# Laying w3 out transposed on the host and giving VectorE four of the x^T copies

**Trace summary.** The page is one execution under the profiler, slowest core; times in us unless marked ns, Lnnn a source line. Parts: engine busy times, 40 slices in busy tenths (PEclk is TensorE's granted clock), DMA queues, the critical chain, the costliest instruction groups (busy, mean ns, idle before and its releaser), DMA issues.

```text
span 1208.6 us, 20525 instructions
## 1 busy us (share of the span) xinstructions
PE 1163.4 (96%) x6960; PEld 999.7 (83%) x6960; DVE 462.9 (38%) x1006; ACT 496.7 (41%) x951; POOL 467.3 (39%) x544
## 2 busy tenths in 40 slices
PE   5999999999899799999999999999959999999998
PEld 4677677676697598989898998989859999898997
DVE  6777777777356421212121211212123131231211
ACT  4677676766551242334333333333342122231211
POOL 4766667664120244546464645555441000000000
PEclk9999999999999899999999999999979999999999
DMA  5332433421423534333333242324230201112000
GB/s 176 107 129 99 140 120 130 140 84 51 131 73 122 200 121 167 101 131 113 117 116 130 100 141 87 138 95 129 95 121 1 79 12 67 41 37 78 9 18 27
DMA packets 57234, 120.11 MB, mean 99 GB/s; under 512 B 10032, under 2 KB 18224, under 8 KB 57200
## 3 DMA queue, kind: packets, MB, share of 16 engines
q1 hardware_dynamic: 50400, 97.64, 23.7%
q0 software_dynamic: 6800, 22.03, 5.6%
HBM read 97.89 MB, written 21.76 MB: 99 GB/s over the span
## 4 chain that ended last, share of the span: by engine, by line
PE 64%; DVE 1%; DMA 1%; ACT 0%; issue 0%; SPq 0%; POOLq 0%; DVEq 0%; ACTq 0%
PE ps L1189 18%; PE ps L1201 18%; PE ps L1237 17%; PE ps L1251 8%; PE ps L1169 2%; PE ps L1212 1%; DMA k_w_raw<-y_scratch 0%; DVE e_w_lo L1368 0%; DMA y_scratch<-e_y_sb,e_dest 0%; DVE e_xT_lo L1362 0%; DVE k_w_raw L1389 0%; DVE e_xT_lo L1395 0%; SPq L1086 0%; ACT e_w_hi L1265 0%; ACT k_w_raw L1311 0%
## 5 line engine op out<-in xcount | busy, mean ns | idle before, releaser
L1120 POOL TENSOR_TENSOR e_w_lo<-k_w_raw,e_w_hi 128x512 fp32r<-128x512 f32 (+1 forms) x97 | 160.2, 1667 | 70.3 <-ACT e_w_hi L1265 69.4
L1189 PE MATMUL ps<-e_xT_hi,e_w_hi 128*128 128x312 f32 x512 | 157.8, 308 | 0.2 <-issue 0.2
L1189 PE MATMUL ps<-e_xT_lo,e_w_hi 128*128 128x312 f32 x512 | 157.4, 307 | 0.0
L1189 PE MATMUL ps<-e_xT_hi,e_w_lo 128*128 128x312 f32 x512 | 157.3, 307 | 0.0
L1377 DVE SCALAR_TENSOR_TENSOR e_hT_lo<-ps,e_hT_hi 128x312 fp32r<-128x312 f32 x128 | 61.8, 483 | 195.9 <-ACT e_hT_hi L1286 195.9
L504 DVE TENSOR_REDUCE neg_max<-ps 128x1 f32<-128x576 f32 x144 | 109.0, 757 | 63.6 <-PE ps L330 59.3
L1237 PE MATMUL ps<-e_xT_hi,e_w_hi 128*128 128x384 f32 x384 | 129.2, 337 | 1.6 <-DVE e_xT_lo L1395 1.6
L1237 PE MATMUL ps<-e_xT_hi,e_w_lo 128*128 128x384 f32 x384 | 129.0, 336 | 0.0
L1237 PE MATMUL ps<-e_xT_lo,e_w_hi 128*128 128x384 f32 x384 | 129.0, 336 | 0.0
L1201 PE MATMUL ps<-e_w_hi,e_hT_hi 128*128 128x512 f32 (+1 forms) x320 | 128.5, 402 | 0.0
L1201 PE MATMUL ps<-e_w_hi,e_hT_lo 128*128 128x512 f32 (+1 forms) x320 | 125.2, 391 | 0.0
(11 more groups left out here) (206 smaller groups left out, 2326.7 us busy)
## 6 DMA issues: line engine op xcount, KB each, us to landing
k_w_raw<-in_moe_w SPq DMA_DIRECT2D x18, 2048.0 KB, 8.4
a_q_raw<-in_q SPq DMA_DIRECT2D x15, 640.0 KB, 4.5
a_k_raw<-in_k SPq DMA_DIRECT2D x15, 576.0 KB, 5.6
k_w_raw<-y_scratch SPq DMA_DIRECT2D x10, 768.0 KB, 5.5
v_sb<-in_v SPq DMA_DIRECT2D x16, 352.0 KB, 2.8
k_raw<-x_scratch SPq DMA_DIRECT2D x18, 256.0 KB, 2.7
out<-e_x_rows SPq DMA_DIRECT2D x18, 256.0 KB, 2.0
x_scratch<-e_x_rows SPq DMA_DIRECT2D x16, 256.0 KB, 2.3
```

What stands on the lines that cost most here:

```text
L1120: nc.gpsimd.tensor_tensor(lo[:, c, :], raw[:, c, :], as_f32(hi[:, c, :]), ALU.subtract).then_inc(lo_sem, 1)
L1189: last = nc.tensor.matmul(ps[:, 2 * (f % 2) + half, 0:HALF], w[:, c, f * P:(f + 1) * P], x[:, c, cols], start=(c == 0 and r == 0), stop=(c ...
```

**Old kernel.**

| | us |
|---|---|
| time, median of three runs | 1210.99 (1210.58 to 1211.58) |
| profiled execution: time, span | 1210.36, 1208.6 |
| TensorE matmul busy | 1163.4 (96%) |
| VectorE, ScalarE, GpSimd busy | 462.9, 496.7, 467.3 |
| TensorE busy between 321 and 352 us (logits' stage) | 31.00 of 31.00, granted clock 0.96 |
| VectorE, ScalarE, GpSimd busy there | 12.62, 22.91, 11.99 |
| TensorE busy between 316 and 321 us | 1.47, granted clock 0.92 |
| TensorE busy between 305 and 316 us (attention) | 9.16 of 11.00, granted clock 1.00 |
| TensorE busy between 352 and 372 us | 20.00, granted clock 1.00 |
| first and last matmul of w3 x w_out begin at | 352.5, 406.6 |

**Computes.**

```python
# attention: 4 x 8 heads, 576 x 64; its output is x, 2304 x 512
scores = scale * np.matmul(q, k.transpose(0, 1, 3, 2))
thresh = np.max(scores, axis=-1, keepdims=True) - tau
...
# mixture of experts: w1 8 x 512 x 1024, w2 8 x 1024 x 512
logits = x @ w_gate
noise_scale = np.log1p(np.exp(x @ w_noise))
noisy_logits = logits + noise_scale * noise
top2 = np.argpartition(-noisy_logits, 2, axis=1)[:, :2]
...
        h = np.maximum(x[mask] @ w1[e], 0.0)
        out[mask] += top2_w[mask, k, None] * (h @ w2[e])
# gated part: w3 1024 x 1024, w_out 1024 x 512
a = x @ w1
b = x @ w2
h = a * b @ w3
return (h @ w_out).astype(np.float32)
```

**Change tried.** The host passes `moe2_w3` transposed, and it is loaded as before into a tile that now holds w3^T. TensorE's 64 transposes of w3 are gone; ScalarE and VectorE read w3^T from SBUF instead of PSUM. The copies of x^T of the tiles 2, 6, 10 and 14 are VectorE's, behind its copy of the logits of the tile before; the other 14 stay ScalarE's. Each engine has a semaphore of its own for them.

```diff
-                sp.dma_start(keep.w3_nat[:, bass.ds(i, 1), :], w3.rearrange("(i p) j -> i p j", p=P)[
+                sp.dma_start(keep.w3T_raw[:, bass.ds(i, 1), :], w3.rearrange("(i p) j -> i p j", p=P)[
...
+        def on_dve(n):
+            return n % 4 == 2
+
+        def copied(n):
+            before = sum(on_dve(i) == on_dve(n) for i in range(n))
+            return (xT_by_dve if on_dve(n) else xT_by_act), before + 1
...
         def _(pe):
-            def transpose_w3(n):
-
-                jc, i0 = n // 2, 4 * (n % 2)
-                if n >= 2:
-                    pe.wait_ge(w3_lo, n - 1)
-                for a in range(4):
-                    last = nc.tensor.transpose(ps[:, 6 + n % 2, a * P:(a + 1) * P],
-                                               w3_nat[:, i0 + a, jc * P:(jc + 1) * P], ident[:])
-                last.then_inc(w3T_done, 1)
-
             def transpose_x(n):
                 pe.wait_ge(x_loaded[n % XB], 16 * (n // XB) + 16)
                 if n >= 2:
-                    pe.wait_ge(xT_copied, n - 1)
+                    pe.wait_ge(*copied(n - 2))
...
             def logits(n):
-                pe.wait_ge(xT_copied, n + 1)
+                pe.wait_ge(*copied(n))
...
             for n in range(TT):
                 transpose_x(n)
-                if n < NT3:
-                    transpose_w3(n)
                 if n >= 1:
                     logits(n - 1)
...
         def _(act):
             for n in range(TT):
-                act.wait_ge(xT_done, n + 1)
-                if n >= 2:
-                    act.wait_ge(logit_done, n - 1)
-                nc.scalar.activation(xT[n % 2], ps[:, n % 2, :].rearrange("p (c t) -> p c t", c=DC), ACT.Copy).then_inc(xT_copied, 1)
+                if not on_dve(n):
+                    act.wait_ge(xT_done, n + 1)
+                    if n >= 2:
+                        act.wait_ge(logit_done, n - 1)
+                    nc.scalar.activation(xT[n % 2], ps[:, n % 2, :].rearrange("p (c t) -> p c t", c=DC), ACT.Copy)\
+                        .then_inc(xT_by_act, 1)
                 if n < NT3:
                     jc, i0 = n // 2, 4 * (n % 2)
-                    act.wait_ge(w3T_done, n + 1)
-                    nc.scalar.activation(w3T_hi[:, jc, i0 * P:(i0 + 4) * P], ps[:, 6 + n % 2, :], ACT.Copy).then_inc(w3_hi, 1)
+                    cols = slice(i0 * P, (i0 + 4) * P)
+                    nc.scalar.activation(w3T_hi[:, jc, cols], w3T_raw[:, jc, cols], ACT.Copy).then_inc(w3_hi, 1)
...
                     nc.vector.tensor_copy(logit[:, n - 1, :], ps[:, 2 + (n - 1) % 2, 0:2 * NE]).then_inc(logit_copied, 1)
+                if on_dve(n):
+                    dve.wait_ge(xT_done, n + 1)
+                    nc.vector.tensor_copy(xT[n % 2], ps[:, n % 2, :].rearrange("p (c t) -> p c t", c=DC)).then_inc(xT_by_dve, 1)
...
-                    nc.vector.tensor_tensor(w3T_lo[:, jc, cols], ps[:, 6 + n % 2, :], as_f32(w3T_hi[:, jc, cols]),
+                    nc.vector.tensor_tensor(w3T_lo[:, jc, cols], w3T_raw[:, jc, cols], as_f32(w3T_hi[:, jc, cols]),
...
+    out["moe2_w3"] = inputs["moe2_w3"].T
```

More of the change, by code:

```diff
@@ L599, in routing @@
         logit = m.sb("r_logit", [P, TT, 2 * NE])
-        wr, noise_sb, w3_nat, wo_nat = keep.wr, keep.noise, keep.w3_nat, keep.w2_raw
+        wr, noise_sb, w3T_raw, wo_nat = keep.wr, keep.noise, keep.w3T_raw, keep.w2_raw
         w3T_hi = m.sb("r_w3T_hi", [P, FC, DFF], F32R)
@@ L634, in routing @@
         tri_step = m.sem("r_tri_step")
-        w3T_done = m.sem("r_w3T_done")
         w3_hi = m.sem("r_w3_hi")
@@ L640, in routing @@
         xT_done = m.sem("r_xT_done")
-        xT_copied = m.sem("r_xT_copied")
+        xT_by_act = m.sem("r_xT_by_act")
+        xT_by_dve = m.sem("r_xT_by_dve")
         logit_done = m.sem("r_logit_done")
@@ L1474, in build @@
             with ExitStack() as inner:
-                keep.w3_nat = inner.enter_context(nc.sbuf_tensor("r_w3_nat", [P, FC, DFF], F32))
+                keep.w3T_raw = inner.enter_context(nc.sbuf_tensor("r_w3T_raw", [P, FC, DFF], F32))
                 keep.wr = inner.enter_context(nc.sbuf_tensor("r_wr", [P, DC, LW], F32))
```

**Estimate beforehand.** TensorE, busy without a gap, was taken to bound the logits' stage: groups of four tiles fall from 6.95 to 5.8 us, 1.15 us each, 4.6 us over sixteen tiles, for 1206.4 us; predicted 1206.5 us, range 1204.3 to 1209.2 us.

**Outcome.** The edit hardly moved the run time (-0.33%).

| | before | changed |
|---|---|---|
| time, median of eight runs, us | 1210.60 (1209.73 to 1211.85) | 1206.80 (1205.70 to 1207.92) |
| ratio to before | | 0.9967 (95%: 0.9956 to 0.9978) |
| profiled execution: span, us | 1208.6 | 1205.1 |
| TensorE matmul busy, us | 1163.4 | 1158.0 |
| first x transpose, first matmul of w3 x w_out, us | 320.51, 352.52 | 320.53, 349.80 |

The kernel is 3.8 us faster by the medians (2.7 to 5.3 us by the interval). In the two traces the logits' stage is 2.74 us shorter. The next fence is the timeline of the changed kernel from one tile's x transposes to those of the tile two later, around a copy of x^T on VectorE; columns as in the earlier trace rows, which its lines answer to.

A forecast was written before the change was run, and what follows sets the result against it.

The forecast's parts named there:

- The cause of the gain: Logits' stage, where TensorE is busy without a gap: removing w3's transposes takes 16 x 0.44 = 7.0 us off its path.
- The main cause of what is missing: Logits' stage: VectorE's copy of x^T stands behind its logits copy of the tile before, so TensorE waits about 0.6 us.
- The price of the wait: Logits' stage: about 0.6 us of TensorE waiting per group of four tiles, making 5.2 + 0.6 = 5.8 us against 6.95 us.
- it just fits: ScalarE in the logits' stage: 5.6 us of copies and high parts per group, just fitting in a group of 5.8 us.
- the case without the wait on VectorE: Logits' stage with TensorE not waiting for VectorE's copies of x^T: the kernel would take 1204 us.
- the gaps of the new stage: Logits' stage: new TensorE gaps could drop its granted clock; little weight, since attention kept the full clock with gaps.
- the way to slower: Logits' stage wholly at the lower clock: 23.4 us become 46.8 us, 15.5 us over before, 1226.5 us; slower 0.04.
- the rival: The slower outcome, the logits' stage at TensorE's lower clock: 1226.5 us; little weight, slower in all 0.04.
- what follows moves forward with the stage: Behind the logits: routing, the w3 x w_out product, loads and gathers move forward by the same 4.6 us.

**Why the prediction was right.**

- The cause of the gain was named rightly. It is 3.8 us, against 4.6 us forecast. The host's layout of w3 takes 64 transposes out of TensorE's queue, which sets the pace of the logits' stage: 0.44 us for each of 16 tiles, 7.0 us. The new layout alone, with all copies of x^T on ScalarE, made the kernel 6.8 us faster (1210.52 to 1203.70 us). The whole change made it 3.8 us faster (1210.60 to 1206.80 us).
- The main cause of what is missing was named too: four copies of x^T stand in VectorE's queue behind a copy that waits for TensorE. Putting them back on ScalarE took 3.1 us off the changed kernel; placing them ahead of that copy in VectorE's queue took 2.1 us off the stage in the traces, and 1.5 us off the median. Moving only them, with w3's transposes kept, cost 1.5 us by the medians, of which the trace shows 1.0 us as waits of TensorE (0.25 us for each). They are a loss with either layout.
- The price of the wait was a little too low. The prediction had a wait of 0.6 us for each of the four and nothing else, a group of four tiles of 5.8 us. The wait is 0.6 us, but the logits' matmuls behind it also issue 0.1 us slower, which makes 0.70 us and 5.90 us. That takes 0.4 us from the predicted 4.6 us.
- One term was missing. The w3 transposes had also covered the very first copy of x^T. Without them TensorE loses 0.55 us, once, when its clock is at the upper level. With both terms the sum is 3.6 us, and with TensorE kept at its full clock the stage of the changed kernel was 3.71 us shorter than that of the kernel before. In the changed kernel as it stands the clock is at the lower level there, the first transposes take longer, and the wait is only 0.07 us. So the sum describes the two kernels at one clock, and that it comes so near to the 3.8 us of the medians is in part chance.
- The prediction reckoned ScalarE's instructions by their durations, 5.6 us for a group with three copies of x^T, and said that it just fits. That was wrong: 0.6 us is the duration of one of its copies, but they start 0.50 to 0.52 us apart. With all 18 copies on ScalarE a group of its instructions is 5.1 us, TensorE's is 5.2 us, and TensorE waited for none of them once its clock was up. So the four copies had no need to move. The prediction gave 1204 us, 7.0 us less, for the case without the wait on VectorE; the kernel that left them on ScalarE took 1203.7 us, 6.8 us less.
- The clock was judged too lightly. The prediction took the gaps of the new stage as the danger and saw that attention's gaps do no harm. The fall comes ahead of the stage, in the 2.7 us in which TensorE waits between attention and the logits, in the kernel before as well. With that wait filled by transposes whose results are not used the kernel before took 1.9 us less and the changed kernel 1.6 us less. So the clock hardly moves the difference of the medians, though in the two profiled executions it hides 1.0 us of the stage's gain (2.74 us seen, 3.71 us at one clock).
- The sum for the way to slower, a stage wholly at the lower clock, has a slip. It takes the stage before as 31.3 us, 18 tiles of 1.74 us, but two of the 18 have no transposes of w3; with them at 1.30 us it is 30.4 us, and the rival's time 0.9 us higher.
- That what follows moves forward with the stage held: from the first matmul of w3 x w_out to the first expert's product it was 68.8 us before and 68.5 us after.
- The time itself came out nearer than the gain, and that is luck: 1206.8 us against 1206.5 us, since the forecast started from 1211.0 us, the median of three runs, and the kernel before has 1210.6 us in eight.

**What to carry to other kernels.**

When work is taken from the engine that sets the pace, look at what it had covered: the copies that the next step needs can come to the surface, at the start of the loop as well as in it. Before moving a copy to relieve an engine, count the distance from start to start of its instructions and not their durations, and look at what stands ahead of the copy in the new queue: an instruction that waits for the pacing engine holds the copy back until that wait ends (here it cost 0.70 us in a tile of 1.30 us). To compare stages between single traces, first read the clock in both.

**What the runs showed of the hardware.**

- VectorE and GpSimd got in each other's way once VectorE read both operands of w3's low part from SBUF. In the changed kernel (timeline):

```profile
324.38 1.27 POOL L715 TENSOR_TENSOR r_wo_lo<-k_w_raw,r_wo_hi 128x512 fp32r<-128x512 f32 x1 [1.46 <-ACT r_wo_hi L807]
324.46 1.73 DVE L834 TENSOR_TENSOR r_w3T_lo<-r_w3T_raw,r_w3T_hi 128x512 fp32r<-128x512 f32 x1
...
328.88 0.68 DVE L834 TENSOR_TENSOR r_w3T_lo<-r_w3T_raw,r_w3T_hi 128x512 fp32r<-128x512 f32 x1
...
328.94 1.75 POOL L715 TENSOR_TENSOR r_wo_lo<-k_w_raw,r_wo_hi 128x512 fp32r<-128x512 f32 x1 [3.29 <-ACT r_wo_hi L807]
```

  Whichever begins second is longer by most of what the first still has to do: VectorE 1.73 instead of 0.68 us where GpSimd had 1.19 us left, GpSimd 1.75 instead of 1.27 us where VectorE had 0.62 us left. In the kernel before, where one operand came from PSUM, VectorE took 0.68 to 0.69 us in all sixteen, also beside GpSimd. The Trainium skill, SBUF — State Buffer, "SBUF: two separate sides", has this as an exclusive lock on the pair of ports that the two share, held for the whole instruction, for a VectorE operation with two SBUF inputs against a GpSimd operation that reads SBUF; the trace agrees. In the changed kernel no logits waited for it.
- The clock's return to the upper level came at about 323.6 us in the kernel before, 325.2 us with only the copies moved, and between 326.5 and 326.7 us in the changed kernel and in those with w3's new layout and no added work, though TensorE was busy from about 320.5 us (320.1 us with only the copies moved) in nearly all that time. The Trainium skill, TensorE: Matmul & The Clock Gate, "What's actually happening", says that this moment varies between runs of the same kernel. The traces here, one of each kernel, can't show it: the two with w3's transposes differ by 1.6 us, and the three without them rise within 0.2 us of each other. The mean granted clocks of whole executions, 0.984 to 0.986 in 19 of the same kernel before, agree with it. The medians with TensorE kept busy speak for a like cost on either side (1.9 and 1.6 us); a systematic part of some tenths of a microsecond stays open.
